# Moving the tiles behind the small constants by 64 bytes, so that all matmul operands of two perceptrons share one place modulo 512 bytes

## The edit

`align()` is new and is called once, behind `b_abs`, the last of the small constants. It moves the place of the next tile up to the next address that equals 16512 modulo 512. The small constants fill 448 bytes, so it skips 64 bytes, and every tile behind them lies 64 bytes higher. The tiles ahead of it (both weight tiles, `x_hi`, `x_lo`, `o_sb`, `w_raw`, the constants) stay where they are. The weights, `x_hi` and `x_lo` begin at byte 128 modulo 512 before and after; `g1_hi`, `g1_lo`, `g2_hi` and `g2_lo` begin at byte 64 modulo 512 before and at 128 after. No instruction is added, taken out or reordered.

```diff
 SBUF_BASE = 16512
+ROW = 512
...
         self.at += -(-size // 32) * 32
         return out
+
+    def align(self):
+
+        self.at += (SBUF_BASE - self.at) % ROW
...
         b_bc = lay.tile("b_bc", 2)
         b_abs = lay.tile("b_abs", 2)
+        lay.align()
         second_plan = lay.at
 
         ident = lay.tile("ident", P)
```

## What the kernel has to compute

```python
def _attn_ref(q, k, v, f_logit):
    f = 1.0 / (1.0 + np.exp(-f_logit))
    for t in range(S):
        state = f[:, :, t, :, None] * state + np.einsum('bhd,bhe->bhde', k[:, :, t], v[:, :, t])
        y[:, :, t] = np.einsum('bhd,bhde->bhe', q[:, :, t], state)
...
def _moe_ref(x, w_in, w_out):
    h = x @ w_in
    g = np.where(h >= 1, h, np.where(h <= -1, 0.0, (h + 1) ** 2 / 4))
    return g @ w_out
...
def _moe2_ref(x, w_in, w_out, a, b):
    h = x @ w_in
    P = a[0] + a[1] * h + a[2] * h * h + a[3] * h * h * h
    Q = 1.0 + np.abs(b[0]) * np.abs(h) + np.abs(b[1]) * h * h
    return (P / (Q + 1e-06)) @ w_out
```

## The kernel as it stood

| | before |
|---|---|
| median of 3 runs | 952.04 us (950.66 to 953.44) |
| profiled execution: time, span | 951.74 us, 950.0 us |
| granted TensorE clock, mean | 0.992 of full speed |
| TensorE busy (matmuls) | 912.9 us, 96% |
| weight loads busy | 742.8 us, 78% |
| VectorE busy | 660.2 us, 69% |
| ScalarE busy | 633.2 us, 67% |
| GpSimd busy | 268.2 us, 28% |

### Profiler output for the unedited kernel

The page is one execution under the profiler, slowest core; times in us unless marked ns, Lnnn a source line. Parts: engine busy times, 40 slices in busy tenths (PEclk is TensorE's granted clock), DMA queues, the critical chain, the costliest instruction groups (busy, mean ns, idle before and its releaser), DMA issues.

```text
span 950.0 us, 12944 instructions
## 1 busy us (share of the span) xinstructions
PE 912.9 (96%) x4626; PEld 742.8 (78%) x4626; DVE 660.2 (69%) x813; ACT 633.2 (67%) x821; POOL 268.2 (28%) x202
## 2 busy tenths in 40 slices
PE   4789999999999999999999979999999999999996
PEld 3678788888888888888888767888888888888884
DVE  7866656555655556555333499988988888898883
ACT  5566664556455554654566688888788787887872
POOL 3454500000010000000054545344334244353223
PEclk9899999999999999999999999999999999999999
DMA  6434313112111211120133220020010010100001
GB/s 188 114 108 119 98 40 106 39 34 63 55 35 34 84 39 56 60 73 1 34 100 92 75 67 1 1 67 0 0 66 0 11 55 0 35 32 0 33 1 37
DMA packets 27511, 48.68 MB, mean 51 GB/s; under 512 B 5312, under 2 KB 8384, under 8 KB 27456
## 3 DMA queue, kind: packets, MB, share of 16 engines
q1 hardware_dynamic: 27456, 48.00, 17.0%
HBM read 36.18 MB, written 9.44 MB: 48 GB/s over the span
## 4 chain that ended last, share of the span: by engine, by line
PE 81%; DVE 10%; issue 4%; ACT 3%; POOL 1%; POOLq 0%; DMA 0%; DVEq 0%; SPq 0%; ACTq 0%
PE acc L1073 19%; PE h_pair L1057 18%; PE acc L1117 18%; PE at_pair L1095 9%; PE h_pair L1095 9%; PE at_pair L999 2%; DVE growth L793 2%; PE at_pair L1018 2%; PE at_pair L1013 2%; PE at_bank L1027 1%; DVE s L884 1%; DVE t L893 1%; DVE s L889 1%; POOL g_lo L513 1%; DVE g L864 1%
## 5 line engine op out<-in xcount | busy, mean ns | idle before, releaser
L513 POOL TENSOR_TENSOR g_lo<-g,g_hi 128x1024 fp32r<-128x1024 f32 x48 | 116.9, 2434 | 231.8 <-DVE t L893 227.3
L864 DVE SCALAR_TENSOR_TENSOR g<-h_pair,t 128x512 f32<-128x512 f32 x96 | 66.4, 692 | 161.4 <-ACT t L618 161.3
L615 ACT ACTIVATE t<-h_pair,half 128x512 f32<-128x512 f32 x96 | 66.0, 688 | 116.2 <-PE h_pair L1057 114.6
L1073 PE MATMUL acc<-g_hi,w_hi 128*128 128x512 f32 x288 | 117.4, 408 | 0.0
L1057 PE MATMUL h_pair<-x_hi,w_hi 128*128 128x512 f32 x288 | 113.3, 393 | 3.2 <-DVE x_lo L857 3.2
L1117 PE MATMUL acc<-g_hi,w_hi 128*128 128x512 f32 x288 | 113.9, 395 | 1.5 <-POOL g_lo L513 1.4
L624 ACT CAST g_hi<-g 128x512 fp32r<-128x512 f32 x96 | 59.6, 621 | 83.2 <-DVE g L864 83.2
L1073 PE MATMUL acc<-g_hi,w_lo 128*128 128x512 f32 x288 | 113.7, 395 | 0.0
L1073 PE MATMUL acc<-g_lo,w_hi 128*128 128x512 f32 x288 | 113.6, 395 | 0.0
L1117 PE MATMUL acc<-g_lo,w_hi 128*128 128x512 f32 x288 | 113.6, 394 | 0.0
L1117 PE MATMUL acc<-g_hi,w_lo 128*128 128x512 f32 x288 | 113.6, 394 | 0.0
(11 more groups left out here) (136 smaller groups left out, 2017.4 us busy)
## 6 DMA issues: line engine op xcount, KB each, us to landing
w_raw<-w SPq DMA_DIRECT2D x32, 384.0 KB, 3.3
f_in<-fC SPq DMA_DIRECT2D x48, 96.0 KB, 2.8
k_in<-kC SPq DMA_DIRECT2D x48, 96.0 KB, 2.5
q_in<-qC SPq DMA_DIRECT2D x48, 96.0 KB, 2.3
mlp_out<-o_sb SPq DMA_DIRECT2D x18, 256.0 KB, 3.1
x_raw<-mlp_out SPq DMA_DIRECT2D x6, 768.0 KB, 4.4
outT<-o_sb SPq DMA_DIRECT2D x18, 256.0 KB, 2.0
v_in<-vC SPq DMA_DIRECT2D x22, 192.0 KB, 2.5
```

Of the source, the lines that this page charges most:

```text
L513: nc.gpsimd.tensor_tensor(g2_lo[r][:, :, :], g2[r][:, :, :], g2_hi[r][:, :, :].bitcast(F32), ALU.subtract).then_inc(lo2_ready, 1)
L615: nc.scalar.activation(t1[n % 2][:, :], h1[n % 2], ACT.Relu, scale=0.5, bias=half[:, :]).then_inc(relu1_ready, 1)
L864: nc.vector.scalar_tensor_tensor(out=g1[n % 2][:, :], in0=h1[n % 2], scalar=1.0, in1=t1[n % 2][:, :], op0=ALU.max, op1=ALU.min).then_inc(g ...
L1073: mm = nc.tensor.matmul(acc[o][:, :], w[:, at:at + P], g[n % R1][:, :], start=(t == 0 and j == 0), stop=(t == TILES - 1 and j == 2))
```

## On the chip

Run time went down by 1.1%.

| | before | after |
|---|---|---|
| median | 951.35 us (950.64 to 953.44, 4 runs) | 941.67 us (940.77 to 942.13, 4 runs) |
| profiled execution: time, span | 951.74 us, 950.0 us | 942.13 us, 940.3 us |
| TensorE busy | 912.9 us | 901.1 us |
| weight loads busy | 742.8 us | 743.7 us |

The ratio after to before is 0.989, 95% interval 0.9874 to 0.9906: faster by 1.1%, about 9.7 us.

What follows compares the result with a forecast made beforehand. TensorE's matmul pace was taken as the bound. Aligned g bursts save 4.8 us in the second perceptron and 4.8 us in the first, about 10 us in all: 942 us, between 934 and 952 us.

Steps and rivals of the forecast that it cites:

- The bound: Where the change acts, TensorE bounds the kernel; four matmul lines carry 73% of the span, and the other engines keep up.
- The reading of the trace: Second perceptron: matmuls reading g take 233 ns against 228 ns for x, because g lies shifted 64 bytes against the weights.
- about 5 us of gain on the x bursts: Both perceptrons: x bursts reaching 227 ns per matmul would save about 1 us and 4 us more; left out of the sum.
- The rival: The 5 ns per g matmul belong to the PSUM bank change, not the address: 952 us; within 0.3% given 0.29.
- The second perceptron: 48 bursts of g in the second perceptron save 0.10 us each, 4.8 us, all on the chain.
- The first perceptron: 96 short bursts of g in the first perceptron fall from 2.09 us to 2.04 us, 4.8 us more.
- 4 us for the x bursts: First perceptron: x bursts at 2.08 us reaching 227 ns per matmul would save about 4 us; not counted.

## Looking back

### Why the prediction was right, and where its terms were off

**The main cause.** Before the change the split g tiles began 64 bytes below the weights, counted modulo 256 bytes; x and the weights began at the same place. TensorE streams one tile through the array while it loads the next weights, and at that distance a matmul of 512 columns took 233.3 ns from start to start in the second perceptron instead of 226.7 ns. The shift of 64 bytes puts g at the weights' place, and the kernel fell from 951.35 to 941.67 us. With the weights alone moved away from x and g, both ran at 233.3 ns and the kernel took 958.78 us; with only the ring and the split g tiles moved it took 940.9 us; with every tile 64 bytes higher 940.3 us. The distance between weights and moving operand is what counts. The overlap stands in the timeline of the kernel after (start us, us, what; PEld is the weight load): each load of 0.19 us runs beside a matmul that has just started.

```profile
703.78 0.39 PE L1101 MATMUL at_pair<-x_hi,w_lo 128*128 x1
703.78 0.19 PEld L1101 LDWEIGHTS at_pair<-x_hi,w_hi 128*128 128x128 f32 x1
704.00 0.39 PE L1101 MATMUL at_pair<-x_hi,w_hi 128*128 x1
```

**The bound.** The prediction held that TensorE's pace bounds the perceptrons, that the other engines keep up, and that every ns of it comes out at the end. That was right for most of the span, from about 126 to 534 us and from 592 us on, and wrong for the two stretches ahead of these, which are told below. Between 600 and 900 us TensorE was busy without a gap before and after, and the windows of the two kernels show that more matmuls fit. The view is busy time by window (us, then each engine's busy time and count, granted clock, share of DMA, GB/s), of the kernel before and then of the one after:

```profile
700.00:800.00 100.00, 100.00 (x436) 81.31 (x435) 87.46 (x73) 81.27 (x82) 42.81 (x18) 1.00 0.05 19
```

```profile
700.00:800.00 100.00, 100.00 (x443) 82.84 (x442) 90.05 (x74) 82.04 (x83) 41.02 (x18) 1.00 0.05 16
```

The granted clock is 1.00 in both, TensorE's 2.4 GHz level, so it is not the clock. VectorE rose from 87.5 to 90.1 us of the 100 and stayed behind TensorE.

**The reading of the trace.** The prediction compared, inside the kernel before, matmuls on x (aligned with the weights, 4.10 us for 18) with matmuls on g (64 bytes off, 4.20 us) and laid the difference to the place. That step was right, and it was the one in doubt: the other difference between the bursts, the change of PSUM bank after every three matmuls on g, is still there and g runs at 226.7 ns all the same, just as fast as x. For that bank change the prediction had also kept about 5 us of gain on the x bursts out of its sum; the doubt was unfounded, though the x bursts gave less than that. The rival, a pace set by the bank change and a time of 952 us, had no part in it.

**The second perceptron.** Forecast were 48 bursts of g times 0.10 us, 4.8 us; measured 5.1 us. Per pair of bursts it was more (g 4.20 to 4.08, x 4.10 to 4.08 us, together 0.14 us), but not all 48 pairs gain. From about 534 to 590 us the chain runs mostly through VectorE, with ScalarE at its start and GpSimd at its end, and a faster matmul is worth nothing there. The chain of the kernel after in order of time, start of the second perceptron:

```profile
562.03 1.28 DVE s L890
563.31 1.15 DVE s L895
564.48 1.23 DVE t L899
565.71 1.14 DVE g L904
566.91 1.16 issue
568.07 1.20 DVE g L914
...
587.60 4.37 PE at_pair L1101 x18
```

The burst that ends this stretch starts at 592.15 us in the kernel before and at 587.60 us here: the lead of 4.8 us at the end of the first perceptron was 4.6 us by then, so the stretch added nothing. The 40 pairs from there on took the lead to 9.9 us. The stretch was missing from the sum; the two errors, a gain per pair taken too small and too many pairs, nearly cancel, by luck.

**The first perceptron.** The sum was 4.8 us, 96 bursts of g at 0.05 us, with 4 us for the x bursts held back as doubtful; measured were 4.8 us in all. The total agrees, its parts do not. The chain of the kernel before and then after, over one period of four steps:

```profile
236.23 2.30 PE acc L1073 x9
238.53 2.08 PE h_pair L1057 x9
240.61 2.10 PE acc L1073 x9
242.71 2.06 PE h_pair L1057 x9
...
247.73 2.12 PE acc L1073 x9
249.85 2.06 PE h_pair L1057 x9
251.91 2.10 PE acc L1073 x9
254.01 2.07 PE h_pair L1057 x9
...
257.61 2.30 PE acc L1073 x9
```

```profile
235.64 2.28 PE acc L1079 x9
237.92 2.04 PE h_pair L1063 x9
239.97 2.04 PE acc L1079 x9
242.01 2.04 PE h_pair L1063 x9
...
247.01 2.10 PE acc L1079 x9
249.11 2.04 PE h_pair L1063 x9
251.15 2.04 PE acc L1079 x9
253.19 2.04 PE h_pair L1063 x9
...
256.77 2.28 PE acc L1079 x9
```

Bursts on g right behind attention matmuls, every second one, come down by only 0.02 us (2.30 to 2.28, 2.12 to 2.10); the others by 0.06 us. The x bursts come down by 0.02 to 0.04 us each, which the sum had left out: part of the loss ran over from g into the x matmuls behind it, as the prediction had read it. Together 0.25 us per period (21.38 us, 236.23 to 257.61, against 21.13 us, 235.64 to 256.77). Over all 96 steps that would be 6.0 us, more than was measured.

The rest is a stretch in which nothing was gained. From 40 to 125 us the two matmul lines make up 19% of the chain of the kernel before, from 126 to 530 us 83%; in the first stretch ScalarE and VectorE, which also do the attention work, carry 57% of it. In the kernel after TensorE still waits for VectorE at 126 us, as the chain in order of time has it:

```profile
124.68 0.67 DVE x_lo L863
125.39 0.70 DVE x_lo L863
...
126.13 2.35 PE h_pair L1063 x9
```

This burst starts at 126.13 us and its like in the kernel before at 125.48 us, so the kernel after was 0.65 us behind by then; why was not tried. From there on it gained 5.4 us in some 80 steps. So the right total of the first perceptron came from errors of opposite sign, the x bursts left out on the one hand and too many steps and too much for the g bursts on the other, and that too was luck.

**Two reads at a time.** The Trainium skill, "TensorE: Matmul & The Clock Gate", "Step-by-step: what each phase is for", says that TensorE has two independent read ports into SBUF and that loading the next weights takes no read bandwidth from the running matmul. By that, the place of the weights against that of the moving operand should not change the pace; here it changed it by 6.6 ns per matmul, and by 17 us between the kernel with the weights apart (958.78 us) and the one with everything aligned (941.67 us), so for these fp32r operands the measurement decides. The Trainium skill, "TensorE: Matmul & The Clock Gate", "Wait — 56ns, not 53.3ns?", gives 215.7 ns from start to start at 512 columns and full clock; the trace's best, 226.7 ns, stays 11 ns above it, and no run here shows why.

**What stays open.** Tried were distances (moving operand minus weights, modulo 256) of 0, 128 and 192 bytes; 32, 64 and 96 were not. That it is the load of the next weights that meets the running read is an inference from the two overlapping and from the distance to the weights being what counts; the runs do not show the collision itself. The profile gives weight loads 188 ns before and after, and the extra time appears only in the distance of matmul starts.

### What to carry to other kernels

Where TensorE is the bound, compare start-to-start distances of equal matmuls that read different tiles: 4.20 against 4.10 us for 18 was all the sign there was, and the page's busy shares (96% before and after) show nothing. If two groups differ, look at the address of each moving tile against that of the weights, modulo 256 bytes here, and pad a few bytes to make them equal. Small constants of odd size between large tiles were what broke it here; and count the gain only for the stretches in which the chain runs through TensorE.

### What the runs showed of the hardware

- The place of the moving operand relative to the weights sets the pace of a 128x128 by 128x512 fp32r matmul: 226.7 ns at a distance of 0 modulo 256 bytes, 233 ns at 128 (4.19 us for 18), 233.3 ns at 192 (4.20 us for 18). The absolute place did not matter where it was tried (weights, x and g all at byte 128 or all at byte 192 modulo 512: both 4.08 us for 18).
- The loss outlasts the tile that causes it: with g at 192 and x at 0, an x burst behind a g burst took 4.10 us instead of 4.08, and in the first perceptron 2.06 to 2.08 us instead of 2.04.
- The bursts right behind small attention matmuls hardly gain when g is aligned (2.30 to 2.28 and 2.12 to 2.10 us); why was not tried.
